# Splitting the next expert's second weights inside every sorted tile, and forming the first sorted tile with one-hot products

## The diff under test

- The w2 of expert e+1 is split inside every slot of expert e: eight copies on ScalarE (seven ahead of the first g_hi, one behind it), six subtractions on VectorE, placed around its relu, g_lo and x_lo, and two (6 and 7) on GpSimd. Every slot repeats the whole split, so an expert with several slots splits the next w2 as often. Between the loops only w1 of expert e+2 is split, on ScalarE and VectorE, without GpSimd.
- The split parts of w2 lie alternately in the space of the dense mixture's xt and w2; the w1 of odd experts lies in the last third of xt and in the raw buffer. w2 of expert 0 is split during the last expert's second chunk.
- The first sorted slot is no longer gathered whole. The first ten token tiles' rows come from a gather through the table so far (multiplied by a diagonal that blanks the places not yet filled); the rows of the last two token tiles come from products of tok with a one-hot matrix, four per tile, accumulated in PSUM. Most of the transposes that filled TensorE's pauses in the sorting are gone.
- The order of the last additions to tok and of the first w1 subtractions on VectorE is changed.

```diff
+    w1_odd_lo = place("w1_odd_lo", [P, KD, FF], F32R, first_raw)
+    w1_raw_b = place("w1_raw_b", [P, KD, FF], F32, second_raw)
+    w1_p = [[[[w[:, kd, c * 512:(c + 1) * 512] for c in range(2)] for kd in range(KD)] for w in w1_s],
+            [[[x[:, kd, 1024:1536] for x in xt] for kd in range(KD)],
+             [[w1_odd_lo[:, kd, c * 512:(c + 1) * 512] for c in range(2)] for kd in range(KD)]]]
+    w2_p = [[[x[:, f // 2, f % 2 * 512:f % 2 * 512 + 512] for f in range(KF)] for x in xt],
+            [[w[:, f, :] for f in range(KF)] for w in w2_s]]
...
+    w1_raw2 = place("w1_raw2", [P, KD, FF], F32, [turned + CT * DM * 4])
...
 
-        def store_x(t):
+        def store_x(t, done):
             sp.wait_ge(m1.y, (E - 1) * TT + t + 2)
-            sp.dma_start(x_rows_v[t // IT, :, t % IT, :], tok[:, t, :]).then_inc(s_x_stored, 16)
+            sp.dma_start(x_rows_v[t // IT, :, t % IT, :], tok[:, t, :]).then_inc(done, 16)
 
         for t in range(2 * CT):
-            store_x(t)
-        sp.wait_ge(m1.up, CH * KF * E + 1)
+            store_x(t, s_x_stored)
+            if t < TT - HOT:
+                sp.dma_start(x_rows_v[(HOT + t) // IT, :, (HOT + t) % IT, :], tok[:, t, :]).then_inc(s_x_filled, 16)
+        sp.wait_ge(s_x_filled, 32)
+        sp.wait_ge(m2.w2_lo, KF)
         sp.wait_ge(m2.w1_in, 16)
-        sp.dma_start(w1_odd_raw[:], m2.wa[1]).then_inc(m2.w1_in, 16)
-        for t in range(2 * CT, TT - 1):
-            store_x(t)
-        sp.wait_ge(m2.w1_lo, 1)
+        sp.dma_start(w1_raw_b[:], m2.wa[1]).then_inc(m2.w1_in, 16)
+        for t in range(2 * CT, HOT):
+            store_x(t, s_x_stored)
+        for t in range(HOT, TT):
+            store_x(t, s_x_last)
+        sp.wait_ge(m1.down, CH * E + 1)
+        sp.wait_ge(m2.w2_in, 16)
+        sp.dma_start(w2_raw_of[1][:], m2.wb[1]).then_inc(m2.w2_in, 16)
+        sp.wait_ge(s_x_stored, 16 * HOT)
+        sp.wait_ge(s_x_last, 32)
+        sp.wait_ge(s_squares, TT)
+        sp.wait_ge(s_xrow_t, 1)
         sp.wait_ge(m2.w1_in, 32)
-        sp.dma_start(w1_raw[:], m2.wa[2]).then_inc(m2.w1_in, 16)
-        store_x(TT - 1)
-        sp.wait_ge(s_x_stored, 16 * TT)
-        sp.wait_ge(s_squares, 2 * CT)
-        sp.wait_ge(m2.w2_in, 16)
-        sp.dma_start(w2_odd_raw[:], m2.wb[1]).then_inc(m2.w2_in, 16)
+        sp.dma_start(w1_raw2[:], m2.wa[2]).then_inc(m2.w1_in, 16)
+        sp.wait_ge(s_p_ready, 1)
+        sp.dma_start(weights_v, per_tok[:, 2, :].rearrange("p (b t) -> p b t", b=B)).then_inc(s_p_stored, 16)
+        sp.wait_ge(s_first_lo, 1)
+        sp.wait_ge(m2.w1_lo, 2)
         sp.wait_ge(m2.w2_in, 32)
         sp.dma_start(w2_raw_of[0][:], m2.wb[2]).then_inc(m2.w2_in, 16)
-        sp.wait_ge(s_p_ready, 1)
-        sp.dma_start(weights_v, per_tok[:, 2, :].rearrange("p (b t) -> p b t", b=B)).then_inc(s_p_stored, 16)
+        sp.wait_ge(s_start, 1)
         for e in range(3, E):
-            done = 1 if e == 3 else e - 1
-            sp.wait_ge(m2.w2_lo, KF * done)
-            sp.wait_ge(s_w2_dve, 4 * done)
+            split_until = sp.value_load(start_i[0:1, e - 2:e - 1], min_val=1, max_val=SLOTS - 1)
             sp.wait_ge(m2.w2_in, 16 * e)
+            sp.wait_ge(m2.w2_lo, KF * (split_until + 1))
+            sp.sem_inc(s_load_go, 1)
             sp.dma_start(w2_raw_of[e % 2][:], m2.wb[e]).then_inc(m2.w2_in, 16)
             sp.wait_ge(m2.w1_lo, e)
             sp.wait_ge(m2.w1_in, 16 * e)
-            sp.dma_start(w1_raw[:], m2.wa[e]).then_inc(m2.w1_in, 16)
+            sp.dma_start(w1_raw2[:], m2.wa[e]).then_inc(m2.w1_in, 16)
...
-        def store_tiles(e):
+        def store_tiles(e, u, w2=True):
             first, end = tile_range(pool, e)
             with pool.Fori(first, end) as i:
                 store(i)
                 gather(p_now[:], weights, idx_now[:, 1:2], s_p)
+                if w2:
+                    for f in (6, 7):
+                        pool.wait_ge(m2.w2_hi, KF * (i + 1) + f - 5)
...
-        upper = [(f, 2) for f in range(4, KF)]
-        store_tiles(0)
-        w2_lo2(1, 1, w2_odd_raw, [(f, 1) for f in range(2, KF - 1)] + [(KF - 1, 3)])
-        w2_lo2(2, 0, w2_raw_of[0], upper)
-        store_tiles(1)
-        w2_lo2(3, 1, w2_raw_of[1], upper)
-        with pool.Fori(1, E // 2 - 1) as e2:
+        with pool.Fori(0, E // 2 - 1) as e2:
             for u in range(2):
-                store_tiles(2 * e2 + u)
-                w2_lo2(2 * e2 + u + 2, u, w2_raw_of[u], upper)
-        for u in range(2):
-            store_tiles(E - 2 + u)
+                store_tiles(2 * e2 + u, u)
+        store_tiles(E - 2, 0)
+        store_tiles(E - 1, 1, w2=False)
...
 
+        def last_rows(t):
+
+            pe.wait_ge(s_hot, t - HOT + 1)
+            for kd in range(KD):
+                mm = pe.matmul(psum[:, 2 + kd, 0:P], tok[:, t, kd * P:(kd + 1) * P], hot[:, t - HOT, :],
+                               start=t == HOT, stop=t == TT - 1)
+            if t == TT - 1:
...
         expert(E - 1, last=True)
-        table_part(TT - 2, 3)
         turn_token(TT - 1, 0)
-        keep_busy(4)
+        keep_busy(6)
         token_logits(TT - 1, 1)
-        keep_busy(8)
-        token_rank(TT - 1, 2)
+        last_rows(HOT)
+        token_rank(TT - 1, 6)
         pe.wait_ge(s_total_in, 1)
-        pe.matmul(psum[0:E, 5, 0:1], counts[:, TT % 2, :], ones_b[:, 0:1], start=True, stop=True).then_inc(s_total, 1)
-        keep_busy(10)
-        table_part(TT - 1, 3)
-        pe.wait_ge(s_added, 3)
-        pe.matmul(psum[:, 4, 0:1], table[0:CELLS, :], ident[0:CELLS, 0:1], start=True, stop=True).then_inc(s_first, 1)
+        pe.matmul(psum[0:E, 1, 32:33], counts[:, TT % 2, :], ones_b[:, 0:1], start=True, stop=True).then_inc(s_total, 1)
+        pe.wait_ge(s_squares, TT)
+        table_part(HOT, 0)
+        pe.wait_ge(s_diag, 1)
+        pe.wait_ge(s_xrow, 16)
+        for kd in range(KD):
+            pe.matmul(psum[:, 2 + kd, 0:P], x_row[:, kd * P:(kd + 1) * P], diag[:], start=False, stop=False)
+        last_rows(TT - 1)
         pe.wait_ge(s_begin_in, 1)
         pe.matmul(psum[0:CELLS, 6, 32:33], earlier[0:E, :], spot[0:E, 5:6], start=True, stop=True)
         pe.matmul(psum[0:1, 6, 48:48 + E + 1], spot[0:E, 4:5], reach[0:E, :], start=True, stop=True).then_inc(s_begin, 1)
+        table_part(TT - 1, 0)
+        pe.wait_ge(s_added, 4)
         pe.wait_ge(s_slot_in, 1)
         pe.matmul(psum[:, 7, 0:COLS], table[0:CELLS, :], slot_of[0:CELLS, :], start=True, stop=True).then_inc(s_slots, 1)
-        pe.wait_ge(m2.routed, 1)
-        keep_busy(12)
+        pe.wait_ge(s_start, 1)
         pe.wait_ge(s_first_lo, 1)
 
         def turn_row(i):
...
                 pe.wait_ge(s_y2, i + 1)
                 for f in range(KF):
                     if f % 4 == 0:
                         pe.wait_ge(s_g_lo, 2 * i + f // 4 + 3)
                     if f == 1:
                         turn_h(i, 1)
-                    mm = matmul_x3(pe, psum[:, 4, :], [g[:, f, :] for g in g_s], [w[:, f, :] for w in w2_p[u]],
+                    mm = matmul_x3(pe, psum[:, 4, :], [g[:, f, :] for g in g_s], [w[f] for w in w2_p[u]],
                                    f == 0, f == KF - 1)
                 mm.then_inc(s_down2, 1)
 
...
-        def w2_hi2(e, u, raw, fs=range(KF)):
+                act.copy(w1_s[0][:, kd, :], raw[:, kd, :]).then_inc(m2.w1_hi, 2)
+
+        def w1_hi2_odd(e, raw, kds=range(KD)):
+            act.wait_ge(m2.w1_in, 16 * e + 16)
+            for kd in kds:
+                for c in range(2):
+                    act.copy(w1_p[1][0][kd][c], raw[:, kd, c * 512:(c + 1) * 512]).then_inc(m2.w1_hi, 1)
+
+        def w2_hi2(e, u, raw, fs):
             act.wait_ge(m2.w2_in, 16 * e + 16)
             for f in fs:
-                act.copy(w2_p[u][0][:, f, :], raw[:, f, :]).then_inc(m2.w2_hi, 1)
...
+        def first_x_hi():
+            act.wait_ge(s_xrow_t, 1)
+            act.copy(x_s[0][:], psum[:, 2:2 + KD, 0:P]).then_inc(s_x_hi, 1)
...
-        def expert2(e, u, more=True):
+        def expert2(e, u, w1=True, w2=True):
             first, end = tile_range(act, e)
             with act.Fori(first, end) as i:
                 y_tile(i)
+                if w2:
+                    act.wait_ge(m2.w2_lo, KF * (i + 1))
+                    w2_hi2(e + 1, 1 - u, w2_raw_of[1 - u], (6, 7, 0, 1, 2, 3, 4))
                 for c in range(2):
                     act.wait_ge(s_g_t, 2 * i + c + 1)
                     act.copy(g_s[0][:, 4 * c:4 * c + 4, :].rearrange("p f i -> p (f i)"),
                              psum[:, 6 + c, :]).then_inc(s_g_hi, 1)
                     if c == 0:
+                        if w2:
+                            w2_hi2(e + 1, 1 - u, w2_raw_of[1 - u], (5,))
                         x_hi(i + 1)
-            if more:
-                w1_hi2(e + 2, u, w1_raw)
-                act.wait_ge(s_down2, end + 1)
-                w2_hi2(e + 2, u, w2_raw_of[u])
-
-        act.wait_ge(s_x_stored, 16 * TT)
```

(209 more changed lines are left out.)

71 lines of the change are left out of this document (28 added, 43 removed).

## What the kernel has to compute

```python
def _moe_ref(x, w_gate, w1, w2):          # x [1536, 512], w1 [8, 512, 1024], w2 [8, 1024, 512]
    ...
    for e in range(E):
        h = np.maximum(x @ w1[e], 0.0)
        out += P[:, e:e + 1] * (h @ w2[e])

def _moe2_ref(x, expert_emb, tau, w1, w2):
    ...
    logits = xn @ en.T / tau
    expert_idx = np.argmax(logits, axis=1)
    ...
    for e in range(E):
        mask = expert_idx == e
        if not mask.any():
            continue
        h = np.maximum(x[mask] @ w1[e], 0.0)
        out[mask] = gate_w[mask, None] * (h @ w2[e])
```

## Baseline

| | before |
|---|---|
| median of three runs | 1644.67 us |
| the profiled execution's own time, its span | 1645.81 us, 1644.0 us |
| TensorE busy over the span | 1591.8 us (97%) |
| stretch 1404.27 to 1487.77: TensorE, VectorE, ScalarE, GpSimd busy | 72.44, 52.40, 47.31, 54.83 us |
| stretch 1525.34 to 1613.70 (88.36 us): the same | 87.87, 31.23, 25.19, 27.80 us |
| granted TensorE clock in these two | 0.94 and 1.00 |
| loads, GB/s in these two | 221 and 58 |
| from 1360 on, TensorE waits for the last additions to tok (three waits) | 4.7 us |
| from 1360 on, TensorE's last wait for gathered rows | 3.9 us |
| VectorE subtraction of a 128x512 slice of w2, mean | 0.68 to 0.77 us |
| GpSimd subtraction of the same, mean | 1.30 to 1.44 us |
| VectorE subtraction of a 128x1024 slice of w1, mean | 1.22 to 1.35 us |

### Profiler output for the unedited kernel

How to read it: one execution, slowest core, us unless ns; L and a number is a source line. 1 busy time by engine, 2 the same in 40 slices (tenths; PEclk the granted TensorE clock), 3 DMA queues, 4 the chain that set the end, 5 groups by cost and what they waited for, 6 DMA issues and landing times.

```text
span 1644.0 us, 21622 instructions
## 1 busy us (share of the span) xinstructions
PE 1591.8 (97%) x7651; PEld 1326.7 (81%) x7652; DVE 622.2 (38%) x1125; ACT 469.7 (29%) x861; POOL 356.2 (22%) x556
## 2 busy tenths in 40 slices
PE   7999999999999999999999999999999998889997
PEld 6999998778888888888888888888888876667886
DVE  5888887343221211211222322221122354754323
ACT  4777777112111110101211211111110233644213
POOL 4455444100300300110030030030021000753323
PEclk8999999999999999999999999999999997899999
DMA  6555553100200110110110020020012023574210
GB/s 150 141 119 122 131 137 124 51 1 0 76 28 1 55 47 0 51 51 0 51 51 0 10 92 0 0 85 17 0 51 77 1 81 125 180 281 144 87 45 24
DMA packets 45303, 110.42 MB, mean 67 GB/s; under 512 B 5894, under 2 KB 7942, under 8 KB 45264
## 3 DMA queue, kind: packets, MB, share of 16 engines
q1 hardware_dynamic: 40960, 100.00, 19.7%
q0 software_dynamic: 3504, 8.14, 1.5%
q10 hardware_dynamic: 800, 1.77, 0.5%
HBM read 81.57 MB, written 7.87 MB: 54 GB/s over the span
## 4 chain that ended last, share of the span: by engine, by line
PE 86%; DVE 5%; issue 3%; POOL 3%; DMA 1%; ACT 1%; POOLq 0%; DVEq 0%; ACTq 0%
PE psum L432 24%; PE psum L434 24%; PE psum L433 24%; PE psum L696 3%; PE psum L685 2%; PE psum L709 1%; PE psum L710 1%; PE psum L686 1%; DMA p_now<-weights,idx_now 1%; PE psum L667 1%; DVE row_min L1262 1%; PE psum L721 1%; PE psum L973 1%; DVE pt_lo L1252 1%; PE psum L813 1%
## 5 line engine op out<-in xcount | busy, mean ns | idle before, releaser
L1124 ACT ACTIVATE h_hi<-psum 128x512 fp32r<-128x512 f32 x192 | 114.7, 598 | 891.8 <-PE psum L434 891.8
L432 PE MATMUL psum<-xt_lo,w_hi 128*128 128x512 f32 x768 | 305.6, 398 | 0.2 <-DVE xt_lo L1355 0.2
L434 PE MATMUL psum<-xt_hi,w_lo 128*128 128x512 f32 x768 | 304.5, 396 | 0.0
L433 PE MATMUL psum<-xt_hi,w_hi 128*128 128x512 f32 x768 | 304.4, 396 | 0.0
L432 PE MATMUL psum<-w_lo,h_hi 128*128 128x512 f32 x768 | 303.6, 395 | 0.0
L433 PE MATMUL psum<-w_hi,h_hi 128*128 128x512 f32 x768 | 300.5, 391 | 0.0
L434 PE MATMUL psum<-w_hi,h_lo 128*128 128x512 f32 x768 | 300.4, 391 | 0.0
L1498 DVE SCALAR_TENSOR_TENSOR h_lo<-psum,h_hi 128x512 fp32r<-128x512 f32 x192 | 132.7, 691 | 368.9 <-ACT h_hi L1124 368.8
L465 POOL CAST w_hi<-w_raw 128x512 fp32r<-128x512 f32 x64 | 40.0, 626 | 823.2 <-PE psum L434 813.9
L1552 DVE SCALAR_TENSOR_TENSOR tok<-psum,route,tok 128x512 f32<-128x512 f32 x84 | 57.5, 744 | 350.3 <-PE psum L434 350.3
L432 PEld LDWEIGHTS psum<-xt_lo,w_hi 128*128 128x128 f32 x768 | 144.6, 188 | 35.1 <-DVE xt_lo L1355 0.4
(11 more groups left out here) (272 smaller groups left out, 1975.4 us busy)
## 6 DMA issues: line engine op xcount, KB each, us to landing
w_raw<-in_moe_w_dram SPq DMA_DIRECT2D x27, 2048.0 KB, 8.2
k_hh<-k_hi SPq DMA_DIRECT2D x32, 192.0 KB, 3.0
w_raw_odd<-in_moe_w_dram SPq DMA_DIRECT2D x3, 2048.0 KB
w_odd_raw<-in_moe_w_dram SPq DMA_DIRECT2D x2, 2048.0 KB, 7.6
k_raw<-in_k_dram SPq DMA_DIRECT2D x8, 384.0 KB, 3.1
v_raw<-in_v_dram SPq DMA_DIRECT2D x16, 192.0 KB, 3.4
k_b<-k_lo SPq DMA_DIRECT2D x16, 192.0 KB, 3.4
x_rows<-tok SPq DMA_DIRECT2D x12, 256.0 KB, 2.1
```

What stands on the lines that cost most here:

```text
L432: pe.matmul(acc, a[0], b[1], start=start, stop=False)
L433: pe.matmul(acc, a[0], b[0], start=False, stop=False)
L434: return pe.matmul(acc, a[1], b[0], start=False, stop=stop)
L1124: act.activation(h_s[0][:, f, :], psum[:, f % 4, :], ACT.Relu).then_inc(m1.h_hi, 1)
```

## On the chip

The edit cost 2.8% of the run time.

The changed kernel takes 1693.34 us, the median of four runs (1684.25 to 1694.56), against 1644.56 us before, measured beside it: a ratio, taken over the single runs, of 1.0283 with a 95% interval of 1.025 to 1.0315 (the two medians alone give 1.030). It is slower by 2.8%. A fifth run took 1692.02 us. The profiled execution is the fastest of them (1684.25 us, span 1682.6 us).

What follows compares the result with a forecast made beforehand. The prediction took TensorE to bound the kernel almost everywhere, with the change acting where it waits. First tile -5.5, last dense part -1.5, tiles 0 to 4 -7 and later tiles +4 gave -10 us: 1635 us, range 1625 to 1645.

Steps and rivals of the forecast that it cites:

- The cost of the later slots: Some eleven later sorted tiles, each carrying the whole next w2 split: 0.4 us more a tile, 4 us more after edge savings.
- the strongest way to a slower kernel: Sorted tiles: VectorE and GpSimd slow each other, 1.2 us more a tile, 1650 us; slower by over 0.2% given 0.09.
- The front: Last tok update to first sorted product: 5 to 6 us less; with the last dense part's 1 to 2 us less.
- the last dense part: End of the dense part, where TensorE waits 4.7 us for tok, partly behind w1 splits: 1 to 2 us less.
- Slots 0 to 4: First five sorted tiles: splits between experts leave the path, 14 us a tile instead of 15.5, 7 us less.
- The six subtractions and eight copies: VectorE and ScalarE work of the w2 split in each later tile: seven copies just fit before g_hi; 0.4 us a tile.
- The sum: Whole kernel: -5.5 -1.5 -7 +4 = -10 us, giving 1635 us.

## Review

### Why the prediction was wrong

I forecast 1635 us (1625 to 1645), 10 us faster; the kernel takes 1693.34, 2.8% slower.

**The main cause: GpSimd's two subtractions stop VectorE in each of slots 4 to 15.** While GpSimd subtracts slices 6 and 7 (two reads from SBUF each, 2.52 us together), VectorE's own subtraction with two SBUF inputs does not run: one instruction of 0.68 us takes 3.43. It stands ahead of g_lo, the remainder of the turned h that the down products need, so TensorE waits 2.75 us and works at a granted clock of 0.50 for about 3 us. A slot takes 17.17 us from slot 4's turn to slot 16's; before the change it was 12.58 from slot 5 on. With only these two subtractions moved to VectorE, the slot took 12.98 us and the kernel 1635.34; with them left out, 12.96 and 1632.18 (one run). The difference between 17.17 and 12.98 over 12 slots is 50 us, and the two profiled spans differ by 51 (1682.6 and 1631.6).

The Trainium skill, "SBUF — State Buffer", section "Who interferes with whom", states this: a DVE instruction with two SBUF inputs contends with a GpSimd instruction that reads SBUF, and the one that comes second blocks fully until the first ends. The trace agrees that one of the two stops in full. It does not show the order: in all of slots 4 to 15 VectorE's instruction begins first by the trace, by 0.36 to 0.39 us, and is the one held. Nor is the time always that of one instruction: VectorE was held over all that followed each other, two here and four at the start (5.50 us for a tensor_scalar over 12 elements). The same section of the Trainium skill says that an operation with at most one SBUF input, outside the modes that use both ports, does not contend: the trace agrees, a relu from PSUM at 1403.24 took 0.69 us beside a GpSimd subtraction (1402.90 to 1404.20). The Trainium skill counts tensor_scalar there among the operations that can use both ports, which fits the 5.50 us of one from SBUF to SBUF.

**The step that failed.** I added up each engine's work in a slot from durations measured when the other was elsewhere: 0.7 us on VectorE and 1.4 on GpSimd, both about right (0.68 and 1.3). I did not ask which of them can run at the same time, so the overlap of the two was the step that failed. The cost of the later slots came to 0.4 us a slot; it is 4.6 (17.17 against 12.58). I did name the collision as the strongest way to a slower kernel, but priced it at 1.2 us a slot, as a mutual slowing, and left the clock out of it. It is a full stop of VectorE that makes TensorE wait 2.75 us, and the clock adds 1.3 to 1.6: from the pause's end to the end of the down products 7.41 us pass instead of 6.13, and with the two subtractions placed 3 us later, the two slots with the pause but without the lower clock took 15.25 and 15.24 us, the others from slot 5 on 16.63 to 16.88.

The kernel before held a warning. In the timeline of the kernel before, around the second slot:

```profile
1430.05 6.02 POOL L583 TENSOR_TENSOR w_lo<-w_raw_odd,w_hi 128x512 fp32r<-128x512 f32 x4
...
1433.16 6.26 DVE L1475 TENSOR_TENSOR w_odd_lo<-w_raw,w_odd_hi 128x1024 fp32r<-128x1024 f32 x4 [0.26 <-ACT w_odd_hi L1111]
```

Four VectorE subtractions of w1 took 6.26 us there, where four of 1.22 are 4.9, and GpSimd's four of w2 took 6.02, where four of 1.3 are 5.2. Their means over the stretch (1353 and 1435 ns) hid it: the longest of the w1 subtractions took 2.31 us. They also show that the price is not fixed. Here GpSimd's subtractions were under way when VectorE's began, and the engines took turns: VectorE's first (1.75 us) was held over one of them, GpSimd's fourth then took 2.28 us, and VectorE's second 2.31. At 1523.34 it went the other way: two VectorE subtractions took their 0.68 us each, and GpSimd's, begun at 1523.69, took 2.08.

**The front, right in direction and too small.** I expected 5 to 6 us less between the last update of tok and the first sorted product; it is 6.1 (17.96 to 11.91). For the last dense part I expected 1 to 2 us less; it is 11.1. The windows of both kernels show where (columns as above; first before, then after the change):

```profile
1340.00:1375.15 35.15, 30.82 (x142) 23.20 (x141) 17.34 (x58) 12.12 (x19) 0.00 (x0) 0.90 0.20 75
1375.15:1386.40 11.25, 7.53 (x33) 5.86 (x33) 5.39 (x16) 1.31 (x3) 0.00 (x0) 0.85 0.59 210
```

```profile
1340.00:1375.15 35.15, 33.64 (x182) 26.25 (x180) 22.46 (x72) 14.25 (x26) 1.30 (x1) 1.00 0.08 28
1375.15:1386.40 11.25, 7.02 (x53) 5.94 (x53) 8.07 (x36) 3.39 (x6) 0.00 (x0) 1.00 0.83 281
```

With VectorE's w1 subtractions mostly behind the additions to tok, TensorE's waits for tok fall from 5.0 to 2.0 us, and the granted clock in the first of these stretches is 1.00 instead of 0.90. The saving in these waits is 3 us. Up to the last update of tok, of the 11.1 us in all, some 6.5 are idle time of TensorE (8.1 before, 1.5 after) and some 4.7 are shorter busy time for about as many products (175 and 182), which goes with the clock; I had not priced it. The two were not separated by an experiment.

**Slots 0 to 4, half right.** I expected 14 us a slot instead of 15.5, since the splits between experts would leave the path. From slot 0's turn to slot 5's a slot takes 15.3 us (1399.53 to 1476.10) after the change and 14.7 with the two subtractions on VectorE (1397.65 to 1471.21), against 15.6 before. The w1 split between experts had not left the path: in the run with the two on VectorE, ScalarE waited 4.5 us for the raw w1 before its copies, eight VectorE subtractions of w1 followed until 1426.8, and slot 2's turn waited 4.65 us for the relu behind them. And before slot 0's turn 6.8 us are lost that I had not seen: GpSimd's four subtractions of w1 of expert 1 held one small operation in VectorE's gate chain for 5.50 us, and relu, behind it, came 5.17 us late. When GpSimd waited for that chain to end, the operation took 0.17 us, and the kernel with the two subtractions on VectorE went from 1635.34 to 1630.24 us.

**What was right.** The six subtractions and eight copies do fit into a slot as I laid them out, at the price I gave: with the two others on VectorE the later slots take 12.97 us each (1471.21 to 1613.88, 11 slots) against 12.58 before, 0.4 us more, and that kernel takes 1635 us. The sum was that of a kernel without the collision in the slots. That its total is the forecast is in part luck: by the profiled runs, slot 0's turn came 12.3 us earlier than before the change where I had 7, slots 0 to 4 saved 4.3 us where I had 7, and only the 4.2 us that slots 5 to 15 cost matched my 4.

**What stays open.** The runs of the changed kernel lie at 1684.25 and at 1692.02 to 1694.56 us, and only the first was traced. The mean granted clock of the others is lower (0.975 to 0.977 against 0.979), but where they spend 8 to 10 us more is not shown. Why the clock fell after most pauses of about 2.04 us in the run with the later subtractions, and not after two, is not shown either, nor what decides which engine is held and over how many instructions.

### What to carry to other kernels

Before splitting elementwise work between VectorE and GpSimd, lay their instructions on one time axis and look for pairs that both read two operands from SBUF. As the worst case, add the whole GpSimd burst, not a share, to the VectorE instruction it meets (other meetings here cost one instruction, or held GpSimd instead), and then see what stands behind that instruction. Here 1.3 us of extra work for an idle stretch of VectorE was free, and handing it to an idle GpSimd cost 4.2 us a slot. In a loop the same meeting comes back: here it did so in all of slots 4 to 15. Look at the longest duration of a group and not only its mean, and price a pause of TensorE together with the lower clock that can follow it.

### What the runs showed of the hardware

- A VectorE subtraction of two SBUF operands that met two GpSimd subtractions in a row lasted 3.43 us instead of 0.68 after the change, and 3.58 with the two placed later, and ended after both. In the second case it had begun, by the trace, 0.49 us earlier (1588.45 against 1588.94) and was held until after GpSimd's second had ended at 1591.46.
- In all these slots the held instruction began while GpSimd's indirect DMA, right ahead of its subtractions, was still going on by the trace (1578.80 to 1579.77 in the slot shown). Where no indirect DMA stood right ahead, as in the kernel before, VectorE was held over one GpSimd subtraction at most (1.75 and 2.31 us for instructions of 1.22), or GpSimd was held instead (2.08 us at 1523.69). Whether the DMA is the reason was not tested, and one VectorE subtraction after the change was held over both without it (2.69 us at 1448.21).
- A tensor_scalar from SBUF to SBUF over 12 elements a partition was held for 5.50 us over four GpSimd subtractions, though it has one tensor input. Where they came later it took 0.17.
- With the two subtractions placed later, the granted clock fell to 0.50 some 1.3 us after work had begun again behind a pause of 2.04 us (1575.96), and stayed there for 3.4 us; after the like pause one slot later it did not fall.
